# Attention stage of a three-stage kernel: one 516-column scan per direction in place of four of 128, and transposed products with unpadded values

## Chip, cores and metric

One core of a Trainium2 chip runs the whole program in one launch. The metric is the device time of one execution in microseconds (us). PE is TensorE, PEld its weight loads, DVE VectorE, ACT ScalarE, POOL GpSimd, SP SyncE, which issues most DMAs.

## What is computed

Gated linear attention for 4 batches of 8 heads, 768 steps, head size 48, in fp32; its output rows go through a greedy capacity router with 8 experts (a ReLU block each), then through a squared-ReLU block. Only the attention stage and the router's logits are touched.

```python
for t in range(S):
    state = alpha[:, :, t, :, None] * state + einsum('bhd,bhe->bhde', k[:, :, t], v[:, :, t])
    y[:, :, t] = einsum('bhd,bhde->bhe', q[:, :, t], state)
x = y.transpose(0, 2, 1, 3).reshape(B * S, H * D)
logits = x @ w_gate
```

## The kernel before

Time is cut into chunks of C = 128 steps, NC = 6 per batch, B = 4 batches: 24 chunks. The 8 heads lie as NP = 4 pairs; the two heads of a pair (HH = 2) stand in partitions 0 to 47 and 64 to 111, so R = 112 rows, with a gap of 16 between, and the four pairs follow each other in the columns. Per chunk:

- VectorE scans alpha backwards (`scan_rest`, L607, into `rest`: the product from each step to the chunk's end), takes the reciprocal of its first column (L610), and scans forwards from it (`scan_start`, L616, over `a_sb` itself). Each is one scan per pair, 4 x 128 columns.
- GpSimd multiplies k by the shifted `rest` (`scale_k`, L416) and q by the forward products (`scale_q`, L412), and multiplies the state (`next_state`, L423).
- TensorE forms scores (L925; contraction over one head's 48 rows), transposes k (L931), forms the products of q with the state (L939), of k and v for the state (L946), and of masked scores and v (L958). For L958 the scores are stationary and v streams, padded with the other head's 48 zero columns, so that `y_ps` holds time in rows and 2 x 48 columns per pair.
- VectorE masks the scores (`mask`, L624, one per head of the pair) and adds k v to the state (`add_kv`, L635 and L637).
- ScalarE copies y to `x_row` (L525), which SyncE stores (L328); TensorE transposes it in three blocks of 128 (L906), ScalarE copies that to `x_col` (L519), and TensorE multiplies it with the router's weights (L912).

The order on each engine is written out by hand. VectorE runs one chunk ahead in its scans: `scan_rest`, `scan_start` of chunk c + 1, masks of c, `add_kv` of c. GpSimd: `scale_k`, `scale_q` of c + 1, `next_state` of c. In the last batch each chunk carries one piece of weights too: `high_fixed` on ScalarE (L506), and `low_fixed` on GpSimd (L430, "low piece") behind `next_state`. SyncE loads chunk c of the next batch when y of chunk c is done. In `attention` of TensorE the order is scores, transposes of k, transposes of the last chunk's x, products with the state, k v, the last chunk's logits, products with v. A matmul of fp32 shows as two passes in the profile.

## Time and profile before

| what | value |
|---|---|
| time, median of 3 runs | 950.26 us |
| lowest and highest run | 946.77, 951.88 us |
| profiled execution: span from first to last instruction | 951.8 us |
| busy: PE, DVE, POOL, ACT | 862.6, 613.7, 304.9, 281.6 us |

The page gives no other time for the profiled execution than its span; it is the number that the prediction's sum starts from. The busy times are sums over the whole program; the attention stage, the first fifth of it, has a balance of its own, so it is read by stretches of time. A timeline row gives start, length, engine, line, operation, what it writes and reads, and a count where neighbours are merged; in brackets stands how long the engine idled before it and what ended that.

### The profile page before, as it was taken

The numbers are of one execution on the slowest core, as the hardware profiler recorded it, in microseconds if no ns is written. First come the engines' busy times: TensorE is split into PE (matmuls) and PEld (weight loads), VectorE is DVE, ScalarE is ACT, GpSimd is POOL, SyncE is SP. The second block draws the span as 40 slices with busy tenths as digits, with TensorE's granted clock in tenths as the row PEclk, the third lists the DMA queues.
The fourth block names the chain that finished last, engine by engine and source line by source line (L and its number), as shares of the span: only waits on it lengthen the run. The fifth ranks groups of instructions, "written<-read, shape, count | busy, mean of one in ns | idle before, by whom it ended". The sixth has DMA issues, their size and how long they took to land.

```text
span 951.8 us, 18794 instructions
## 1 busy us (share of the span) xinstructions
PE 862.6 (91%) x6536; PEld 811.6 (85%) x6536; DVE 613.7 (64%) x1402; ACT 281.6 (30%) x525; POOL 304.9 (32%) x285
## 2 busy tenths in 40 slices
PE   4999988813399999999999999999999999999996
PEld 4988987812298999999999899988999999999995
DVE  8889999487766755775576558556755763353210
ACT  1212222220313341343225123513432252344332
POOL 5444456450102430342035113402430251242132
PEclk9979997755599999999999999999999999999998
DMA  6766553220400220040012002300310230031000
GB/s 158 188 204 159 154 149 94 91 68 1 157 1 2 85 99 0 25 127 29 0 66 91 25 0 69 113 0 0 115 66 0 65 92 25 1 122 61 1 1 25
DMA packets 50166, 65.02 MB, mean 68 GB/s; under 512 B 30160, under 2 KB 33232, under 8 KB 50128
## 3 DMA queue, kind: packets, MB, share of 16 engines
q1 hardware_dynamic: 47056, 55.08, 19.5%
q0 software_dynamic: 3072, 9.44, 3.1%
q8 instruction: 23, 0.38, 0.2%
q14 instruction: 15, 0.12, 0.0%
HBM read 55.06 MB, written 9.44 MB: 68 GB/s over the span
## 4 chain that ended last, share of the span: by engine, by line
PE 77%; DVE 15%; issue 4%; POOL 1%; DMA 1%; ACT 0%; SPq 0%; DVEq 0%; ACTq 0%; POOLq 0%
PE bank L1016 16%; PE bank L1018 14%; PE bank L1017 14%; PE bank L1093 8%; PE bank L1094 7%; PE bank L1095 7%; PE bank L976 5%; DVE rest L607 5%; DVE a_sb L616 3%; DVE probs L624 2%; PE bank L958 2%; DVE ge L721 1%; PE bank L925 1%; PE bank L1026 1%; PE bank L999 1%
## 5 line engine op out<-in xcount | busy, mean ns | idle before, releaser
L478 POOL TENSOR_TENSOR h_lo<-sq_h,h_hi 128x384 fp32r<-128x384 f32 x128 | 141.1, 1103 | 457.9 <-ACT h_hi L573 457.9
L852 DVE SCALAR_TENSOR_TENSOR sq_h<-bank,relu_h 128x384 f32<-128x384 f32 x128 | 71.2, 556 | 126.5 <-ACT relu_h L568 121.9
L1016 PE MATMUL bank<-x_hi,wi_hi 128*128 128x384 f32 x384 | 132.4, 345 | 0.4 <-DVE x_lo L846 0.4
L1093 PE MATMUL bank<-wo_hi,h_hi 128*128 128x384 f32 x384 | 132.5, 345 | 0.0
L1018 PE MATMUL bank<-x_hi,wi_lo 128*128 128x384 f32 x384 | 129.6, 337 | 0.0
L1017 PE MATMUL bank<-x_lo,wi_hi 128*128 128x384 f32 x384 | 129.3, 337 | 0.0
L1094 PE MATMUL bank<-wo_lo,h_hi 128*128 128x384 f32 x384 | 129.1, 336 | 0.0
L1095 PE MATMUL bank<-wo_hi,h_lo 128*128 128x384 f32 x384 | 128.9, 336 | 0.0
L573 ACT CAST h_hi<-sq_h 128x384 fp32r<-128x384 f32 x128 | 65.7, 513 | 150.4 <-DVE sq_h L852 146.3
L568 ACT ACTIVATE relu_h<-bank 128x384 f32<-128x384 f32 x128 | 62.5, 489 | 98.7 <-PE bank L1018 98.7
L560 ACT ACTIVATE h_hi<-bank 128x384 fp32r<-128x384 f32 x64 | 31.5, 492 | 173.0 <-PE bank L1018 173.0
L976 PEld LDWEIGHTS bank<-ge,best 128*8 128x8 bf16 x1344 | 42.3, 87 | 42.5 <-DVE ge L721 31.6
L976 PE MATMUL bank<-ge,best 128*8 128x63 bf16 (+1 forms) x1344 | 50.7, 189 | 28.1 <-DVE ge L721 27.9
L1016 PEld LDWEIGHTS bank<-x_hi,wi_hi 128*128 128x128 f32 x384 | 72.1, 188 | 2.0 <-issue 1.0
L1093 PEld LDWEIGHTS bank<-wo_hi,h_hi 128*128 128x128 f32 x384 | 72.1, 188 | 1.0 <-POOL h_lo L478 0.2
L1094 PEld LDWEIGHTS bank<-wo_lo,h_hi 128*128 128x128 f32 x384 | 72.2, 188 | 0.0
L1017 PEld LDWEIGHTS bank<-x_lo,wi_hi 128*128 128x128 f32 x384 | 72.2, 188 | 0.0
L1095 PEld LDWEIGHTS bank<-wo_hi,h_lo 128*128 128x128 f32 x384 | 72.1, 188 | 0.0
L1018 PEld LDWEIGHTS bank<-x_hi,wi_lo 128*128 128x128 f32 x384 | 72.1, 188 | 0.0
L1016 PE MATMUL bank<-x_hi,w_hi 128*128 128x384 f32 x192 | 68.7, 358 | 1.2 <-DVE x_lo L835 1.2
L841 DVE SCALAR_TENSOR_TENSOR h_lo<-bank,h_hi 128x384 fp32r<-128x384 f32 x64 | 35.1, 556 | 52.5 <-ACT h_hi L560 46.9
L1016 PE MATMUL bank<-h_hi,w_hi 128*128 128x384 f32 x192 | 66.7, 348 | 0.0
(158 smaller groups left out, 1710.5 us busy)
## 6 DMA issues: line engine op xcount, KB each, us to landing
raw<-in_w SPq DMA_DIRECT2D x48, 512.0 KB, 4.3
a_sb<-in_alpha SPq DMA_DIRECT2D x48, 96.0 KB, 2.3
k_sb<-in_k SPq DMA_DIRECT2D x48, 96.0 KB, 2.3
q_sb<-in_q SPq DMA_DIRECT2D x48, 96.0 KB, 2.3
v_sb<-in_v SPq DMA_DIRECT2D x48, 96.0 KB, 2.7
x_rows<-x_row SPq DMA_DIRECT2D x24, 192.0 KB, 1.9
raw<-in_w_in SPq DMA_DIRECT2D x6, 512.0 KB, 4.1
raw<-in_w_out SPq DMA_DIRECT2D x6, 512.0 KB, 3.6
```

What stands on the lines that cost most here:

```text
L478: gp.tensor_tensor(h_lo[:, (FB1 + m) % NB, :], sq_h[:, m % 2, :], h_hi[:, (FB1 + m) % NB, :].bitcast(fp32), ALU.subtract).then_inc(s_sqlo, 1)
L568: sc.activation(relu_h[:, m % 2, :], h_ps[(DB + FB1 + m) % NB][:, 0:CAP], ACT.Relu).then_inc(s_relu, 1)
L573: sc.copy(h_hi[:, (FB1 + m) % NB, :], sq_h[:, m % 2, :]).then_inc(s_sqhi, 1)
L607: last = V.tensor_tensor_scan(rest[:, c % 2, p, ::-1], back, back, 1.0, ALU.mult, ALU.bypass)
L852: V.scalar_tensor_tensor(sq_h[:, m % 2, :], h_ps[(DB + FB1 + m) % NB][:, 0:CAP], 0.0, relu_h[:, m % 2, :], ALU.max, ALU.mult).then_inc(s_f ...
L976: last = T.matmul(count_ps[0:E, 0:cands], best[:, c, :], ge[:, c, 0:cands], start=(c == 0), stop=(c == NT - 1))
L1016: T.matmul(ps, w_hi, m_hi_, start=start, stop=False)
L1017: T.matmul(ps, w_hi, m_lo_, start=False, stop=False)
L1018: return T.matmul(ps, w_lo, m_hi_, start=False, stop=stop)
L1093: T.matmul(ps, h_hi[:, o, toks], wo_hi[:, cols], start=(m == 0), stop=False)
L1094: T.matmul(ps, h_hi[:, o, toks], wo_lo[:, cols], start=False, stop=False)
L1095: last = T.matmul(ps, h_lo[:, o, toks], wo_hi[:, cols], start=False, stop=(m == FB2 - 1))
```

## The change

- Each pair's columns get one more, the gap column (G = 129), so a direction is one scan of NP x G = 516 columns. Alpha is 0 there (padded on the host, and cleared by GpSimd in the 16 gap rows) and the added operand is 1 (`one_at_gap`), or forwards the next pair's reciprocal (`inv_at`), which restarts the product. The forward scan writes a tile of its own, `fwd`.
- In the products with v, v is stationary (48 columns) and the scores stream (128 columns); the result `yt_ps` has a head's features in rows and 4 x 128 time columns. The products with the state are turned round in the same way, and at a batch's first chunk four products with zeros stand in their place.
- v is loaded as it lies, 384 columns, with one DMA. The state has 112 columns per pair for 96.
- ScalarE copies `yt_ps` straight to `x_col` (112 x 512). The logits take four products with 112 rows for three with 128. Rows for the store come from four transposes of `x_col`, one chunk later, and SyncE stores them after the next loads.

Cut to what matters:

```diff
+    G = C + 1
...
-            a_sb = sb("a_sb", [R, NC, NP, C], fp32, early)
-            v_sb = sb("v_sb", [C, NC, NP, HH, PD], fp32, early)
-            rest = sb("rest", [R, 2, NP, C], fp32, early)
-            inv_all = sb("inv_all", [R, NP, 1], fp32, early)
+            a_sb = sb("a_sb", [R, NC, NP * G], fp32, early)
+            v_sb = sb("v_sb", [C, NC, DM], fp32, early)
+            rest = sb("rest", [R, 2, NP * G], fp32, early)
+            fwd = sb("fwd", [R, 2, NP * G], fp32, early)
+            one_at_gap = sb("one_at_gap", [R, NP * G], fp32, early)
+            inv_at = sb("inv_at", [R, 1 + NP * G], fp32, early)
...
-            state = sb("state", [R, 2, NP, PD], fp32, early)
-            state_t = sb("state_t", [R, NP, PD], fp32, early)
+            state = sb("state", [R, 2, NP, R], fp32, early)
+            state_t = sb("state_t", [R, NP, R], fp32, early)
...
-            x_col = sb("x_col", [P, DB, C], fp32, early)
-            wg = sb("wg", [P, DB, WIDE], fp32, early)
+            x_col = sb("x_col", [R, W], fp32, early)
+            wg = sb("wg", [R, NP, WIDE], fp32, early)
...
-        y_ps, kt_ps, kv_ps, xt_ps, count_ps, logit_ps = bank[2:8]
+        yt_ps, kt_ps, kv_ps, xt_ps, count_ps, logit_ps = bank[2:8]
...
+        def by_pair(x):
...
+            return x.rearrange("r (p g) -> r p g", p=NP)
...
-                for dst, src in ((a_sb, aT), (k_sb, kT), (q_sb, qT)):
+                for hh in range(HH):
+                    s = aT[bass.ds(b, 1), c, hh].rearrange("o d p t -> (o d) (p t)")
+                    sp.dma_start(a_sb[H1 * hh:H1 * hh + D, c, :], s).then_inc(s_first_a if first else s_in[c], 16)
+                for dst, src in ((k_sb, kT), (q_sb, qT)):
...
-                        sp.dma_start(dst[H1 * hh:H1 * hh + D, c, :, :], s).then_inc(
-                            s_first_a if first and dst is a_sb else s_in[c], 16)
-                rows_v = v[bass.ds(b, 1), c].rearrange("o t (p h d) -> (o t) p h d", p=NP, h=HH)
-                for hh in range(HH):
-                    sp.dma_start(v_sb[:, c, :, hh, hh * D:(hh + 1) * D], rows_v[:, :, hh]).then_inc(s_in[c], 16)
+                        sp.dma_start(dst[H1 * hh:H1 * hh + D, c, :, :], s).then_inc(s_in[c], 16)
+                sp.dma_start(v_sb[:, c, :], v[bass.ds(b, 1), c].rearrange("o t m -> (o t) m")).then_inc(s_in[c], 16)
...
+            sp.wait_ge(s_gap_a, 2)
...
-            sp.wait_ge(s_gap_a, 2)
+            sp.wait_ge(s_gap_a, 4)
...
                 for c in range(NC):
-                    store_rows(b, c)
...
+                    store_rows(b, c)
...
-            gp.memset(a_sb[32:64, 0:1], 1.0).then_inc(s_gap_a, 1)
-            gp.memset(a_sb[32:64, 1:NC], 1.0).then_inc(s_gap_a, 1)
+            gp.memset(by_pair(a_sb[32:64, 0])[:, :, 0:C], 1.0).then_inc(s_gap_a, 1)
+            gp.memset(by_pair(a_sb[32:64, 0])[:, :, C:G], 0.0).then_inc(s_gap_a, 1)
...
+            gp.memset(one_at_gap[:], 0.0).then_inc(s_cst, 1)
+            gp.memset(inv_at[:], 0.0).then_inc(s_cst, 1)
+            pool.wait_ge(s_cst, 1)
+            gp.memset(by_pair(one_at_gap[:])[:, :, C:G], 1.0).then_inc(s_cst, 1)
+            pool.wait_ge(s_cst, 3)
+            every = a_sb[32:64, 1:NC].rearrange("r c (p g) -> r (c p) g", p=NP)
+            gp.memset(every[:, :, 0:C], 1.0).then_inc(s_gap_a, 1)
+            gp.memset(every[:, :, C:G], 0.0).then_inc(s_gap_a, 1)
+            pool.wait_ge(s_gap_a, 4)
...
                 need(pool, s_scan, b * NC + c + 1)
-                gp.tensor_tensor(q_sb[:, c], q_sb[:, c], a_sb[:, c], ALU.mult).then_inc(s_q, 1)
+                gp.tensor_tensor(q_sb[:, c], q_sb[:, c], by_pair(fwd[:, c % 2])[:, :, 0:C], ALU.mult).then_inc(s_q, 1)
...
                 need(pool, s_rest, b * NC + c + 1)
-                gp.tensor_tensor(k_sb[:, c, :, 0:C - 1], k_sb[:, c, :, 0:C - 1], rest[:, c % 2, :, 1:C],
-                                 ALU.mult).then_inc(s_k, 1)
+                gp.tensor_tensor(k_sb[:, c], k_sb[:, c], by_pair(rest[:, c % 2])[:, :, 1:G], ALU.mult).then_inc(s_k, 1)
...
-                                 rest[:, (c + 1) % 2, :, 0:1].to_broadcast([R, NP, PD]), ALU.mult).then_inc(s_state, 1)
+                                 by_pair(rest[:, (c + 1) % 2])[:, :, 0:1].to_broadcast([R, NP, R]), ALU.mult
+                                 ).then_inc(s_state, 1)
...
+            def columns(i):
...
+                need(act, s_y, i + 1)
+                need(act, s_logit, i)
+                need(act, s_xt, i)
+                sc.copy(x_col[:], yt_ps[0:R, 0:W]).then_inc(s_xc, 1)
...
+            def rows(b, c):
...
+                need(act, s_xt, b * NC + c + 1)
+                need(act, s_store[c % 2], 16 * (b * (NC // 2) + c // 2))
+                sc.copy(x_row[:, c % 2, :].rearrange("t (p h d) -> t p h d", p=NP, h=HH),
+                        xt_ps[:].rearrange("t (p h r) -> t p h r", p=NP, h=HH)[:, :, :, 0:D]).then_inc(s_xr, 1)
...
+                    if c > 0 or not first:
+                        columns(i - 1)
...
                     if c > 0 or not first:
-                        need(act, s_xt, i)
-                        need(act, s_logit, i - 1)
-                        sc.copy(x_col[:], xt_ps[:, 0:DM].rearrange("p (a r) -> p a r", a=DB)).then_inc(s_xc, 1)
+                        rows(b, c - 1)
...
-                    need(act, s_y, i + 1)
-                    need(act, s_store[c % 2], 16 * (b * (NC // 2) + c // 2))
-                    need(act, s_xt, i - 1)
-                    sc.copy(x_row[:, c % 2, :], y_ps[:, 0:DM]).then_inc(s_xr, 1)
...
-            sc.copy(x_col[:], xt_ps[:, 0:DM].rearrange("p (a r) -> p a r", a=DB)).then_inc(s_xc, 1)
+            columns(NT - 1)
+            rows(B - 1, NC - 1)
...
+                    dve.wait_ge(s_cst, CST0)
...
                 need(dve, s_k, b * NC + c)
-                for p in range(NP):
-                    back = a_sb[:, c, p, ::-1]
-                    last = V.tensor_tensor_scan(rest[:, c % 2, p, ::-1], back, back, 1.0, ALU.mult, ALU.bypass)
-                last.then_inc(s_rest, 1)
+                V.tensor_tensor_scan(rest[:, c % 2, ::-1], a_sb[:, c, ::-1], one_at_gap[:, ::-1], 0.0, ALU.mult, ALU.add
+                                     ).then_inc(s_rest, 1)
                 need(dve, s_rest, b * NC + c + 1)
-                V.reciprocal(inv_all[:], rest[:, c % 2, :, 0:1]).then_inc(s_inv, 1)
+                V.reciprocal(inv_at[:, 0:NP * G:G], rest[:, c % 2, 0:NP * G:G]).then_inc(s_inv, 1)
...
                 need(dve, s_inv, b * NC + c + 1)
-                for p in range(NP):
-                    last = V.tensor_tensor_scan(a_sb[:, c, p, :], a_sb[:, c, p, :], a_sb[:, c, p, :],
-                                                inv_all[:, p], ALU.mult, ALU.bypass)
-                last.then_inc(s_scan, 1)
+                V.tensor_tensor_scan(fwd[:, c % 2], a_sb[:, c], inv_at[:, 1:1 + NP * G], inv_at[:, 0:1], ALU.mult, ALU.add
+                                     ).then_inc(s_scan, 1)
...
-                    cols = slice(D * hh, D * hh + D)
-                    kv = kv_ps[rows, 0:NP * PD].rearrange("p (a n) -> p a n", a=NP)[:, :, cols]
+                    cols = slice(H1 * hh, H1 * hh + D)
+                    kv = kv_ps[rows, 0:NP * PD].rearrange("p (a n) -> p a n", a=NP)[:, :, D * hh:D * hh + D]
...
-            for hh in range(HH):
-                other = (1 - hh) * D
-                V.memset(v_sb[:, :, :, hh, other:other + D], 0.0).then_inc(s_gap_q, 1)
...
-            def x_columns(i, slot_):
-                need(pe, s_xr, i)
-                need(pe, s_xc, i - 1)
-                for db in range(DB):
-                    last = T.transpose(xt_ps[:, db * C:(db + 1) * C], x_row[:, slot_, db * P:(db + 1) * P], ident[:])
+            def x_rows(i):
+                need(pe, s_xr, i - 1)
+                need(pe, s_xc, i)
+                for p in range(NP):
+                    last = T.transpose(xt_ps[:, p * P:p * P + R], x_col[:, p * C:(p + 1) * C], ident[0:R, 0:R])
...
                 need(pe, s_xc, i)
-                for db in range(DB):
-                    last = T.matmul(logit_ps[:, bass.ds((i - 1) * E, WIDE)], x_col[:, db, :], wg[:, db, :],
-                                    start=(db == 0), stop=(db == DB - 1))
+                for p in range(NP):
+                    last = T.matmul(logit_ps[:, bass.ds((i - 1) * E, WIDE)], x_col[:, p * C:(p + 1) * C], wg[:, p, :],
+                                    start=(p == 0), stop=(p == NP - 1))
...
-                    if c > 0 or not first:
-                        x_columns(i, (c + 1) % 2)
-                    need(pe, s_xr, i)
+                    need(pe, s_xc, i)
...
                         need(pe, s_state, b * KV + c)
-                        for p in range(NP):
-                            T.matmul(y_ps[:, p * PD:(p + 1) * PD], q_sb[:, c, p, :], state[:, c % 2, p, :],
-                                     start=(p == 0), stop=False)
+                    for p in range(NP):
+                        T.matmul(yt_ps[0:R, p * C:(p + 1) * C], state[:, c % 2, p, :] if c > 0 else one_at_gap[:, 0:R],
+                                 q_sb[:, c, p, :], start=(p == 0), stop=False)
+                    if c > 0 or not first:
+                        x_rows(i)
...
                         for p in range(NP):
-                            both = v_sb[:, c, p].rearrange("t h (g d) -> t (h g) d", d=D)[:, 0::HH + 1, :]
...
-                                            both, start=(p == 0), stop=(p == NP - 1))
+                                            v_sb[:, c, p * PD:(p + 1) * PD], start=(p == 0), stop=(p == NP - 1))
...
-                    if first and c == 0:
-                        pe.wait_ge(s_gap_q, 5 + HH)
-                    for hh in range(HH):
-                        need(pe, s_prob, HH * i + hh + 1)
-                        for p in range(NP):
-                            last = T.matmul(y_ps[:, p * PD:(p + 1) * PD], probs[:, c % 2, hh, p, :], v_sb[:, c, p, hh],
-                                            start=(c == 0 and hh == 0 and p == 0), stop=(hh == HH - 1 and p == NP - 1))
+                    need(pe, s_prob, HH * (i + 1))
+                    for p in range(NP):
+                        for hh in range(HH):
+                            last = T.matmul(yt_ps[H1 * hh:H1 * hh + D, p * C:(p + 1) * C],
+                                            v_sb[:, c, p * PD + hh * D:p * PD + (hh + 1) * D], probs[:, c % 2, hh, p, :],
+                                            start=False, stop=(p == NP - 1))
...
-            x_columns(NT, (NT - 1) % 2)
+            x_rows(NT)
...
-        "in_q": by_columns(q), "in_k": by_columns(k), "in_alpha": by_columns(alpha),
+        "in_q": by_columns(q), "in_k": by_columns(k),
+        "in_alpha": np.pad(by_columns(alpha), [(0, 0)] * 5 + [(0, 1)]),
...
```

VectorE, second chunk of the first batch; `rest` is the backward scan, `a_sb` or `fwd` the forward one. Before:

```order
L607 SCALAR_TENSOR_TENSOR rest<-a_sb 112x128 x4
L610 RECIPROCAL inv_all<-rest 112x4
L616 SCALAR_TENSOR_TENSOR a_sb<-a_sb,inv_all 112x128 x4
L624 TENSOR_TENSOR probs<-bank,causal 128x512 x2
L637 TENSOR_TENSOR state_t<-bank,state 48x4x48 x2
```

and with the change:

```order
L633 SCALAR_TENSOR_TENSOR rest<-a_sb,one_at_gap 112x516
L636 RECIPROCAL inv_at<-rest 112x4
L641 SCALAR_TENSOR_TENSOR fwd<-a_sb,inv_at 112x516
L648 TENSOR_TENSOR probs<-bank,causal 128x512 x2
L661 TENSOR_TENSOR state_t<-bank,state 48x4x48 x2
```

Each group of four scans is a single one; masks, reciprocal and state add stand where they stood.

TensorE in the third chunk. Before:

```order
L925 MATMUL bank<-q_sb,k_sb 128x128 x8
L931 MATMUL bank<-ident,k_sb 128x112 x4
L906 MATMUL bank<-ident,x_row 128x128 x3
L939 MATMUL bank<-state,q_sb 128x96 x4
L946 MATMUL bank<-v_sb,k_rows 112x96 x4
L912 MATMUL bank<-wg,x_col 128x96 x3
L958 MATMUL bank<-v_sb,probs 128x96 x8
```

and with the change:

```order
L946 MATMUL bank<-q_sb,k_sb 128x128 x8
L952 MATMUL bank<-ident,k_sb 128x112 x4
L958 MATMUL bank<-q_sb,state 112x128 x4
L927 MATMUL bank<-ident,x_col 128x112 x4
L966 MATMUL bank<-v_sb,k_rows 112x96 x4
L933 MATMUL bank<-wg,x_col 128x96 x4
L976 MATMUL bank<-probs,v_sb 48x128 x8
```

The transposes of x (L906, now L927) moved behind the products with the state, and the widths and counts of L906, L912, L939 and L958 changed.

SyncE at the second chunk of the first batch. Before:

```order
L328 DMA x_rows<-x_row 128x384
L320 DMA a_sb<-in_alpha 48x512 x2
L320 DMA k_sb<-in_k 48x512 x2
L320 DMA q_sb<-in_q 48x512 x2
L324 DMA v_sb<-in_v 128x4x48 x2
```

and with the change:

```order
L327 DMA a_sb<-in_alpha 48x516 x2
L331 DMA k_sb<-in_k 48x512 x2
L331 DMA q_sb<-in_q 48x512 x2
L332 DMA v_sb<-in_v 128x384
L336 DMA x_rows<-x_row 128x384
```

The store of a chunk's rows now follows the loads in each turn, and v is one DMA.

## Rows read from the trace of the kernel before

**Rows 1.** Busy time by stretches: length, busy (instructions) of PE, PEld, DVE, ACT, POOL; clock; DMA

```profile
54.00:63.00 9.00, 8.94 (x51) 8.14 (x51) 6.33 (x15) 1.49 (x3) 2.76 (x3) 0.52 0.48 122
99.70:132.90 33.20, 31.50 (x307) 29.76 (x307) 32.50 (x66) 6.75 (x15) 16.20 (x15) 1.00 0.60 156
```

**Rows 2.** VectorE in order of time: start, length, line, operation, count [wait before]

```profile
126.30 1.29 DVE L624 TENSOR_TENSOR probs<-bank,causal 128x512 f32<-128x512 f32 x2
...
128.25 1.99 DVE L607 TENSOR_TENSOR_SCAN rest<-a_sb 112x128 f32<-112x128 f32 x4
...
130.49 2.43 DVE L616 TENSOR_TENSOR_SCAN a_sb<-a_sb,inv_all 112x128 f32<-112x128 f32 x4
132.95 1.29 DVE L624 TENSOR_TENSOR probs<-bank,causal 128x512 f32<-128x512 f32 x2
...
138.10 1.25 DVE L624 TENSOR_TENSOR probs<-bank,causal 128x512 f32<-128x512 f32 x2
```

**Rows 3.** VectorE in order of time, start of the program

```profile
7.17 1.61 DVE L616 TENSOR_TENSOR_SCAN a_sb<-a_sb,inv_all 112x128 f32<-112x128 f32 x4
...
12.94 1.37 DVE L607 TENSOR_TENSOR_SCAN rest<-a_sb 112x128 f32<-112x128 f32 x4 [1.74 <-POOL cand_no L449]
```

**Rows 4.** GpSimd in order of time, same round as rows 2

```profile
128.49 0.83 POOL L423 TENSOR_TENSOR state<-state_t,rest 112x384 f32<-112x384 f32 x1 [0.78 <-DVE state_t L637]
130.42 1.09 POOL L416 TENSOR_TENSOR k_sb<-k_sb,rest 112x508 f32<-112x508 f32 x1 [1.09 <-DVE rest L607]
```

**Rows 5.** All engines in order of time, first round with a low piece

```profile
140.02 4.28 DVE L607 TENSOR_TENSOR_SCAN rest<-a_sb 112x128 f32<-112x128 f32 x4
140.07 1.00 POOL L423 TENSOR_TENSOR state<-state_t,rest 112x384 f32<-112x384 f32 x1 [0.53 <-DVE state_t L635]
...
141.03 2.35 POOL L430 TENSOR_TENSOR wi_lo<-raw,wi_hi 128x1024 fp32r<-128x1024 f32 x1
...
146.91 1.29 DVE L624 TENSOR_TENSOR probs<-bank,causal 128x512 f32<-128x512 f32 x2
```

**Rows 6.** Scans by line: shortest/median/longest in ns, first and last start

```profile
L607 DVE TENSOR_TENSOR_SCAN rest<-a_sb x96: 360/399/3309, 5.6 to 171.5; 112x128 f32<-112x128 f32 x96
...
L616 DVE TENSOR_TENSOR_SCAN a_sb<-a_sb,inv_all x96: 450/453/1303, 7.2 to 174.0; 112x128 f32<-112x128 f32 x96
...
L800 DVE TENSOR_TENSOR_SCAN run<-tot x8: 207/208/209, 238.5 to 833.4; 128x24 f32<-128x24 f32 x8
```

**Rows 7.** TensorE in order of time, one chunk at the full clock

```profile
71.49 1.16 PE L925 MATMUL bank<-q_sb,k_sb 48*128 48x128 f32 x16
72.58 0.60 PE L931 MATMUL bank<-ident,k_sb 112*128 112x112 f32 x4
73.02 0.49 PE L906 MATMUL bank<-ident,x_row 128*128 128x128 f32 x3
73.35 1.03 PE L939 MATMUL bank<-state,q_sb 112*128 112x96 f32 x8
74.22 0.95 PE L946 MATMUL bank<-v_sb,k_rows 128*112 128x96 f32 x8
75.00 0.83 PE L912 MATMUL bank<-wg,x_col 128*128 128x96 f32 x6
75.67 1.95 PE L958 MATMUL bank<-v_sb,probs 128*128 128x96 f32 x16
77.55 0.71 PE L925 MATMUL bank<-q_sb,k_sb 48*128 48x128 f32 x8
```

**Rows 8.** TensorE in order of time, last chunk, at the low clock

```profile
177.21 2.08 PE L925 MATMUL bank<-q_sb,k_sb 48*128 48x128 f32 x16
...
182.85 3.62 PE L958 MATMUL bank<-v_sb,probs 128*128 128x96 f32 x16
```

**Rows 9.** SyncE's DMA issues in order of time: loads of v, a store

```profile
9.27 1.22 SPq L324 DMA_DIRECT2D v_sb<-in_v  x2
...
129.96 0.39 SPq L328 DMA_DIRECT2D x_rows<-x_row  x1
```

More of the change, by code:

```diff
@@ L42, in gla_greedy_moe_ffn_kernel @@
     KV = NC - 1
+    CST0 = 3
     WIDE = HH * D
@@ L339, in _ @@
                 if c == 1:
-                    sp.dma_start(wg[:, :, 0:E], w_gate.rearrange("(t p) e -> p t e", p=P)).then_inc(s_wg, 16)
+                    rows_g = w_gate.rearrange("(p h d) e -> h d p e", p=NP, h=HH)
+                    for hh in range(HH):
+                        sp.dma_start(wg[H1 * hh:H1 * hh + D, :, 0:E], rows_g[hh]).then_inc(s_wg, 16)
             def load_fixed(n):
@@ L672, in _ @@
             dve.wait_ge(s_logit, NT)
-            dve.wait_ge(s_cst, 15)
+            dve.wait_ge(s_cst, CST0 + 15)
             flat = key_hi[:].rearrange("p t e -> p (t e)")
```

14 lines of the change are left out of this document (6 added, 8 removed).

## The prediction, made before the changed kernel had run

> **What bounds the kernel now.** I read the busy time by stretches first, then VectorE, GpSimd and TensorE in order of time, then single operations. The attention stage ends near 190 us of the span; the change touches nothing behind it, so what follows stays. In the warm stretch from 99.7 to 132.9 us VectorE is busy 32.50 of 33.20 us, TensorE 31.50, GpSimd 16.20 [rows 1]. Two engines are nearly full, and VectorE is the one that never rests. Its round from mask to mask is 132.95 - 126.30 = 6.65 us; over a batch's last chunk, which has no state to build, it is 138.10 - 132.95 = 5.15 us [rows 2]. Of the 23 intervals between the masks of two chunks eleven are of the first kind and three of the second, four hold a low piece of GpSimd's (one of these at the low clock), and the other five are at the start or bound by a TensorE on its low clock.
>
> VectorE is not at arithmetic all that time. Four forward scans without company take 1.61 us [rows 3], yet 2.43 us in the round [rows 2]: GpSimd's multiply of k, 1.09 us, began 0.07 us ahead of them [rows 4], and they end at 132.92, 1.41 us behind its end at 131.51. So 0.20 us of a scan's start is hidden in such a wait. The four `rest` scans take 1.37 us alone [rows 3] and 1.99 in the round [rows 2], with the state multiply of 0.83 us inside them [rows 4]. **Scans and GpSimd's multiplies take turns**, and what becomes of the turns decides this case. Where a low piece follows the state multiply, one scan stood through both, 1.00 and 2.35 us: the group took 4.28 us, and GpSimd did not let VectorE in between its two instructions [rows 5].
>
> **The scans.** Eight scans of 128 become two of 516. What 516 costs no row shows. A scan of 24 elements takes 0.208 us, one of 128 takes 0.399 (median of `rest`) or 0.453 (forward) [rows 6]. The slopes are 1.84 and 2.36 ns per element, so 516 gives 0.208 + 492 x 1.84 ns = 1.11 us for `rest` and 1.37 us forward, 2.48 together. The lower end is the shortest `rest` scan, 0.360 us: slope 1.46 ns, 0.93 us. The upper end is the dearest row as it stands, 0.453 x 516 / 128 = 1.83 us. I take the slopes, which come from the same operation at two lengths.
>
> **The round afterwards**, from the start of the `rest` scan, which VectorE issues as soon as it has added the state:
> - The scan ends at 1.11; the state multiply behind it gets its turn 0.20 us before that, at 0.91. Before, it slipped in between two short scans; that gap is gone.
> - It has 448 columns for 384: 0.83 x 448 / 384 = 0.97, to 1.88.
> - The multiply of k needs only `rest`, which is there, and follows at once, as the low piece does in rows 5: 1.10 (512 columns for 508), to 2.98. The reciprocal lies under this.
> - The forward scan ends 1.37 - 0.20 = 1.17 later, at 4.15; the masks start 0.03 later (132.92 to 132.95).
> - Masks and state add up to the next `rest` scan stay: 128.25 - 126.30 = 1.95 [rows 2].
>
> Together 6.13 us for 6.65: 0.52 us a round, **5.7 us for eleven**. Over a batch's last chunk there is no state multiply: 1.11 + 0.08 (gap ahead of the multiply of k, an estimate from the 0.07 above) + 1.10 + 1.17 + 0.03 + 1.21 (two masks, an estimate) = 4.70 for 5.15; 0.45 x 3 = 1.4 us. With a low piece, mask to mask: 1.92 (140.02 - 138.10) + 0.91 + 0.97 + 2.35 + 1.10 + 1.17 + 0.03 = 8.45, for 146.91 - 138.10 = 8.81 [rows 2, 5]; three at the full clock, 1.1 us.
>
> **TensorE.** Its chunk is 77.55 - 71.49 = 6.06 us. By starts, the products with v take 1.88 us for 16 passes, logits 0.67 for 6, transposes of x 0.33 for 3, state products 0.87 for 8 [rows 7]. Now the stationary v has 48 columns, and the two heads go to different output partitions. The nearest row is the scores, 16 passes of 128 columns in two halves of the input rows, 72.58 - 71.49 = 1.09 us; the upper end is today's 1.88. I take 1.1. Logits become 8 passes (0.89), the transposes 4 (0.44), and the state products load 112 and stream 128 columns for 128 and 96 (0.93). Sum: 6.06 - 0.78 + 0.22 + 0.11 + 0.06 = 5.67 us, under 6.13, so VectorE stays the bound. The products with v now wait for both masks, 0.6 us later than for one, which eats most of their 0.78. ScalarE's copy of y to `x_col` is what state products, transposes and logits wait for; its copies take 6.75 us for 15, 0.45 each [rows 1], and scores and transposes of k, 73.02 - 71.49 = 1.53 us, cover it. At a batch's last chunk only the scores do. The state is ready about when TensorE comes to it, and VectorE asks for the products of v with k about 1 us after they end. The extra products at c = 0 wait for no state.
>
> At the low clock TensorE is the bound: from 54 to 63 us the granted clock was 0.52, near its level of 1.2 GHz [rows 1], and the products with v took 3.62 us against 2.08 for scores [rows 8]. Such a chunk saves 1.5 there and pays twice the additions above: 0.75 net. Four such chunks (two after 58 us, one after 164, the last) give 3.0 us. At the stage's end one transposing step leaves the chain of the logits and a product of four replaces one of three: 0.2.
>
> **The start.** VectorE reaches chunk 1 at 12.94 us [rows 3], when its loads are in. v's two issues took 1.22 us, one store of the same 128 x 384 takes 0.39 [rows 9], and two v loads stand ahead of that point: 1.7 us of SyncE's queue goes. GpSimd clears three new tiles first, which delays the clearing of `a_sb` by somewhat over 1 us; SyncE waits for it beside VectorE's last clearing, which ends later. TensorE then has eight passes more in the first chunk (some 1.7 us at the low clock, 0.87 doubled) and 1.5 us less for v. I take 1.8 us, with 0 and 3 as ends. The clearing of the gaps of `v_sb` leaves idle time only. On SyncE the store moves behind the next chunk's seven loads and, in the last batch, the weight load stands behind the store; that load serves a piece three chunks on, and x is read only after the stage: nothing. The DMA engines are busy 0.60 of the time [rows 1], and one run of 384 values for many of 48 only helps: nothing.
>
> **Sum**: 5.7 + 1.4 + 1.1 + 3.2 + 1.8 = 13.2 us. Against the profiled execution (span 951.8; the highest run is 951.88, so little lies around it) that is 938.6 us. The median of the runs is 1.6 lower; I say 938.
>
> **Rivals.**
> - *VectorE gets in between two multiplies* (17%). The forward scan then ends at 1.88 + 1.17 = 3.05, the multiplies of k and q lie under masks and state add, and TensorE's 5.7 us bounds the round: 0.95 x 11 = 10.5 for 5.7 us, and some 1.5 us more in the low-piece rounds: 932 us. Rows 5 speak against it. The Trainium skill, SBUF — State Buffer, "Who interferes with whom", has the later instruction block until the first finishes; by that rule this rival is the outcome, as the waiting scan would be next. The trace disagrees: the wait in rows 5 outlasted the first multiply by all of the second.
> - *TensorE becomes the bound* (20%): the products with v don't overlap and stay at 1.88. Its chunk is then 6.06 + 0.39 + 0.1 for one more change of shape (an estimate) = 6.55; the eleven rounds give 1 us, low-clock chunks lose 0.75 each, start and low pieces give 2: 951 us, no change. Against it stand the scores, which share the array already. The Trainium skill, TensorEngine Tiling (Array Packing), "Key Properties", has a change of tiling mode drain the engine. The trace has such a change around each group of scores, within the 1.09 us.
> - *Long scans are no cheaper; slower than before* (8%). At 1.83 us each the round is 1.63 + 0.97 + 1.10 + 1.63 + 0.03 + 1.95 = 7.31: 0.66 x 11 = 7.3 us more, 2.2 and 2.5 more in the other two kinds, less 4 for start and low-clock chunks: 960 us. It decides from 3.2 us for both scans on (13.2 us over 18 rounds is 0.73 above 2.48). The slopes speak against it.
> - *The clock falls more often* (10%). A chunk's TensorE work of 5.7 us doubles to 11.4 where the round is 6.1; one or two such chunks more leave 943 to 949, three 954. TensorE's share of the round, 5.67 of 6.13, is that of 6.06 in 6.65, so little speaks for it.
>
> **How the numbers follow.** My forecast has 45%, between 934 and 944 by the ends of scan and start. The range takes in the first rival and nearly all of the second: 930 to 951. A measurement can tell 0.5%, 4.8 us, from no change. Faster by more: forecast, first rival, and parts of the clock's and the second's cases, 0.70; within it 0.18; slower 0.12.
>
> **What would show it.** Right: a `rest` scan near 1.1; a forward scan that ends 1.2 us behind a multiply of k that touches a state multiply; masks 6.1 us apart; products with v near 1.1 a chunk; a stage that ends near 177. Wrong: a forward scan between state and k multiplies (first rival), masks that wait for scores (second), scans of 1.6 without company (third), more of the stage at a clock near 0.5 than the four chunks above (fourth).

## The result, and the profile after

The changed kernel takes 912.39 us (median of 4 runs, 912.13 to 912.8) against 951.07 us of the kernel before in the same rounds: ratio 0.9605, 95% interval 0.9575 to 0.9634. It is 38.7 us faster; 13 were forecast, and the range ended at 930.

| what | before | after |
|---|---|---|
| span of the profiled execution | 951.8 us | 910.4 us |
| first mask starts | 16.81 | 14.86 |
| last mask starts | 179.34 | 145.01 |
| router's first key copy (the stage's end) | 190.14 | 150.57 |
| from there to the end | 761.7 | 759.8 |

The 41.4 us of span, from the starts of the masks of the 24 chunks:

| intervals from mask to mask | before, sum | after, sum | gain | forecast |
|---|---|---|---|---|
| up to the first mask | 16.81 | 14.86 | 1.95 | 1.8 |
| 11 of the ordinary round | 72.7 | 60.2 | 12.5 | 5.7 |
| 3 behind a batch's last chunk | 16.1 | 16.5 | -0.4 | 1.4 |
| 3 with a low piece, full clock before | 26.5 | 22.0 | 4.4 | 1.1 |
| the other 6 (start, low clock, stage end) | 47.2 | 31.3 | 15.9 | 3.0 |
| last mask to the router | 10.8 | 5.6 | 5.2 | 0.2 |
| behind the stage | 761.7 | 759.8 | 1.9 | 0 |

One round after, all engines in order of time (TensorE's weight loads and the DMA issues, which stand between, left out):

```profile
101.05 1.29 DVE L648 TENSOR_TENSOR probs<-bank,causal 128x512 f32<-128x512 f32 x2
...
101.79 0.94 PE L966 MATMUL bank<-v_sb,k_rows 128*112 128x96 f32 x8
101.96 1.18 POOL L431 TENSOR_TENSOR q_sb<-q_sb,fwd 112x512 f32<-112x512 f32 x1
...
102.56 1.06 PE L933 MATMUL bank<-wg,x_col 112*128 112x96 f32 x8
102.77 0.72 DVE L661 TENSOR_TENSOR state_t<-bank,state 48x192 f32<-48x192 f32 x2 [0.43 <-PE bank L966]
...
103.52 1.23 DVE L633 TENSOR_TENSOR_SCAN rest<-a_sb,one_at_gap 112x516 f32<-112x516 f32 x1
...
103.55 1.08 PE L976 MATMUL bank<-probs,v_sb 128*48 128x128 f32 x16
103.77 1.72 POOL L441 TENSOR_TENSOR state<-state_t,rest 112x448 f32<-112x448 f32 x1 [0.63 <-DVE state_t L661]
...
104.56 1.16 PE L946 MATMUL bank<-q_sb,k_sb 48*128 48x128 f32 x16
...
105.00 1.57 DVE L641 TENSOR_TENSOR_SCAN fwd<-a_sb,inv_at 112x516 f32<-112x516 f32 x1
105.45 2.11 POOL L435 TENSOR_TENSOR k_sb<-k_sb,rest 112x512 f32<-112x512 f32 x1
...
106.61 0.69 DVE L648 TENSOR_TENSOR probs<-bank,causal 128x512 f32<-128x512 f32 x1
```

Read GpSimd and VectorE together. The forward scan is issued at 105.00, while the state multiply runs (to 105.49). It ends at 106.57, and the multiply of k, 1.18 us without company, shows 2.11: the scan ran first, the multiply of k stood behind it. The masks follow at 106.61, 5.56 us behind the last ones. VectorE now stands idle, 0.43 us, for TensorE's products of v with k (L966), and TensorE leaves no gap: the scores follow the products with v at 104.56, 1.01 us behind their start. **TensorE bounds the round**; this is the first rival, not the forecast.

Cheaper scans are the smaller part of what shortened VectorE's own round. Without company the new scans take 1.17 and 1.41 us, the four short ones took 1.37 and 1.61 [rows 3]: 0.4 us less. Where TensorE is not the bound, in the second round of a batch, VectorE has no gap and its masks stand 5.16 us apart, for 6.65: 1.5 us less. The other 1.1 us is time that scans stood waiting for GpSimd's multiplies. Such a round, VectorE in order of time:

```profile
52.36 1.29 DVE L648 TENSOR_TENSOR probs<-bank,causal 128x512 f32<-128x512 f32 x2
...
55.92 1.57 DVE L641 TENSOR_TENSOR_SCAN fwd<-a_sb,inv_at 112x516 f32<-112x516 f32 x1
57.52 1.29 DVE L648 TENSOR_TENSOR probs<-bank,causal 128x512 f32<-128x512 f32 x2
```

The scans by line (shortest, median, longest in ns), `rest` first:

```profile
L633 DVE TENSOR_TENSOR_SCAN rest<-a_sb,one_at_gap x24: 1169/1233/1979, 5.7 to 136.0; 112x516 f32<-112x516 f32 x24
```

The forward scan:

```profile
L641 DVE TENSOR_TENSOR_SCAN fwd<-a_sb,inv_at x24: 1411/1574/3893, 7.1 to 137.5; 112x516 f32<-112x516 f32 x24
```

A round with a low piece, VectorE and GpSimd in order of time:

```profile
114.03 1.92 POOL L441 TENSOR_TENSOR state<-state_t,rest 112x448 f32<-112x448 f32 x1 [0.62 <-DVE state_t L659]
...
115.47 3.89 DVE L641 TENSOR_TENSOR_SCAN fwd<-a_sb,inv_at 112x516 f32<-112x516 f32 x1
...
115.91 2.35 POOL L449 TENSOR_TENSOR wi_lo<-raw,wi_hi 128x1024 fp32r<-128x1024 f32 x1
...
118.22 2.10 POOL L435 TENSOR_TENSOR k_sb<-k_sb,rest 112x512 f32<-112x512 f32 x1
```

Here the scan does not get in behind the state multiply: it stands through the low piece too, as in [rows 5], and gets in behind that.

Busy time by stretches; the first is one where [rows 1] had a clock of 0.52:

```profile
54.00:63.00 9.00, 9.00 (x109) 8.20 (x109) 8.31 (x12) 2.42 (x5) 8.08 (x6) 1.00 1.00 294
```

Longer stretches, same columns:

```profile
24.00:60.00 36.00, 36.00 (x409) 33.27 (x406) 33.37 (x46) 10.09 (x19) 30.77 (x19) 1.00 0.82 235
60.00:96.00 36.00, 36.00 (x419) 33.14 (x419) 33.77 (x44) 10.19 (x19) 30.33 (x19) 1.00 0.72 210
...
120.00:144.00 24.00, 20.15 (x210) 18.02 (x212) 22.91 (x25) 7.72 (x13) 24.00 (x15) 0.93 0.35 111
```

TensorE is never idle from 24 to 96 us, its granted clock stays at 1.00, and the only one of these stretches below it lies among the low pieces. There TensorE waits for the masks (busy 20.15 of 24.00 us), and VectorE for its turns with GpSimd, whose records, these waits included, fill 24.00 of 24.00. The DMA engines are busy all of the time from 54 to 63, behind three loads of weights that SyncE issued at 50.61; in the long stretches their share is 0.82 and 0.72, for 0.67 and 0.68 before.

### The profile page after: what moved, and what is told of

Same layout as the page of the kernel before. It is cut to its first block, busy times and chain, and to the rows that moved or that the text cites. A ratio compares the mean times of both kernels' runs of the same rounds, so it can differ in the third digit from the quotient of the medians.

```text
span 910.4 us, 18812 instructions
## 1 busy us (share of the span) xinstructions
PE 833.1 (92%) x6640; PEld 781.2 (86%) x6640; DVE 584.5 (64%) x1256; ACT 286.6 (31%) x525; POOL 338.1 (37%) x290
## 2 busy tenths in 40 slices
DMA packets 28293, 65.05 MB, mean 71 GB/s; under 512 B 5216, under 2 KB 11360, under 8 KB 28256
## 4 chain that ended last, share of the span: by engine, by line
PE 86%; DVE 7%; POOL 3%; issue 2%; DMA 1%; ACT 0%; SPq 0%; DVEq 0%
PE bank L1035 17%; PE bank L1037 15%; PE bank L1036 15%; PE bank L1112 8%; PE bank L1113 7%; PE bank L1114 7%; PE bank L995 5%; PE bank L946 2%; PE bank L976 2%; PE bank L958 2%; PE bank L933 2%; DVE ge L742 1%; PE bank L966 1%; PE bank L1045 1%; PE bank L1018 1%
```

## The experiments

Every time stands beside the kernel before in the same rounds: 950.61 us for e1 to e4, 953.68 for e5 to e8, 951.82 for e9 to e12. What compares two variants is their own medians and their masks. Of longer edits the lines that matter are shown.

**e1 and e2: each half alone.** e1 is the kernel before with only the long scans (the new tiles stand where the weights' low parts come later, v stays padded and is loaded twice). e2 is the changed kernel with its scans cut again. The edit of e2 (one direction), then that of e1 (the other):

```diff
-                V.tensor_tensor_scan(fwd[:, c % 2], a_sb[:, c], inv_at[:, 1:1 + NP * G], inv_at[:, 0:1], ALU.mult, ALU.add
-                                     ).then_inc(s_scan, 1)
+                for p in range(NP):
+                    pair = slice(p * G, p * G + C)
+                    last = V.tensor_tensor_scan(fwd[:, c % 2, pair], a_sb[:, c, pair], inv_at[:, 1 + p * G:1 + p * G + C],
+                                                inv_at[:, p * G:p * G + 1], ALU.mult, ALU.add)
+                last.then_inc(s_scan, 1)
```

```diff
-                for p in range(NP):
-                    back = a_sb[:, c, p, ::-1]
-                    last = V.tensor_tensor_scan(rest[:, c % 2, p, ::-1], back, back, 1.0, ALU.mult, ALU.bypass)
-                last.then_inc(s_rest, 1)
+                V.tensor_tensor_scan(rest[:, c % 2, ::-1], a_sb[:, c, ::-1], one_at_gap[:, ::-1], 0.0, ALU.mult, ALU.add
+                                     ).then_inc(s_rest, 1)
```

> The kernel before with the single scans of 516 columns and their tiles alone; products with v, padded values, copies and store as before. Theory A (two engines near full, the slower one sets the round, and a TensorE that never waits keeps its clock): VectorE's round falls to 5.1 us, TensorE's 6.06 us stays, so masks come 6.1 us apart in place of 6.65, 6 us for eleven rounds; low-piece rounds fall from 8.8 to about 7.4 (4 to 5 us); TensorE waits less and its clock should fall less often, up to 10 us more: 928 to 938 us. Theory B (the scans bring nearly all of the 38 us): 912 to 918. Theory C (the scans matter little, the products bring it): 947 to 951.

> The changed kernel with four scans per direction again (129 columns backwards, 128 forwards), all else as changed. Theory A: VectorE bounds the round again at 6.5 to 6.7 us, TensorE has 5.56 us of work and waits, its clock falls at some places as before: 938 to 948 us. Theory B: the same, near 947. Theory C: 912 to 918.

e1: 925.85 us, ratio 0.9726 (0.9667 to 0.9786). e2: 946.50 us, ratio 0.9956 (0.9922 to 0.999). So of 38.2 us the scans alone give 24.8 (Theory A had 13 to 23, so it was too low) and all the rest alone 4.1; 9.3 come only with both. The masks say why. In e1 they stand 6.06 us apart, TensorE's old chunk to the hundredth; in e2 6.73 to 6.86, longer than before: VectorE is the bound, and its `rest` group, which has the larger state multiply inside, takes 2.11 us for 1.97, the forward group 2.52 for 2.42. The shorter products pay only where TensorE is the bound, and it is that only with the long scans: 5.56 for 6.06 us.

**e3: the order of the prediction.** One wait puts the forward scan behind the multiply of k:

```diff
                 need(dve, s_inv, b * NC + c + 1)
+                need(dve, s_k, b * NC + c + 1)
```

> The changed kernel with one wait more: the forward scan waits until GpSimd's multiply of k is done, which is the order that the prediction assumed. Its own sum for such a round is 6.13 us (now 5.56). If that step of the prediction was mis-sized only by this order: masks 6.1 to 6.3 us apart, 0.6 to 0.7 us more in some 14 rounds, 921 to 927 us. If the order does not matter because TensorE bounds the round anyway: 912 to 914 us.

934.94 us, ratio 0.9819 (0.9759 to 0.9878): 22.5 us above the changed kernel. VectorE and GpSimd in order of time:

```profile
68.39 1.23 DVE L633 TENSOR_TENSOR_SCAN rest<-a_sb,one_at_gap 112x516 f32<-112x516 f32 x1
68.63 1.73 POOL L441 TENSOR_TENSOR state<-state_t,rest 112x448 f32<-112x448 f32 x1 [0.87 <-DVE state_t L662]
...
70.32 1.18 POOL L435 TENSOR_TENSOR k_sb<-k_sb,rest 112x512 f32<-112x512 f32 x1
...
71.61 1.29 DVE L642 TENSOR_TENSOR_SCAN fwd<-a_sb,inv_at 112x516 f32<-112x516 f32 x1 [1.77 <-POOL k_sb L435]
...
72.93 1.29 DVE L649 TENSOR_TENSOR probs<-bank,causal 128x512 f32<-128x512 f32 x2
```

The round is 6.50 us, for 6.13 in the prediction (a semaphore's way and a scan that starts only then make up the rest). The eleven ordinary rounds sum to 71.4 us for 60.2, 11.2 of the 22.5; the four low-piece rounds, 8.80 for 7.35, are 5.8 more. The expectation, 921 to 927, had 0.6 to 0.7 us in some 14 rounds, which was too little. That 934.94 lies near the forecast of 938 is in part luck: against the kernel before, these eleven rounds gain 1.3 us for the 5.7 forecast, and the six intervals at the start, the low clock and the stage's end gain 7.9 for 3.0.

**e4: TensorE filled.** The kernel before with products whose result nothing reads (identity by mask, 96 columns, three a chunk, six at the program's first chunk and at each batch's last) ahead of the products with v.

```diff
+                    for n in range(6 if first and c == 0 else 6 if c == KV else 3):
+                        T.matmul(count_ps[:, 0:PD], ident[:], causal[:, 0:PD], start=True, stop=True)
```

> The kernel before with 3 products of two constants (6 where the chunk is a batch's last or the program's first) into an unused bank ahead of the products with v, that is, in the time in which TensorE waits for the masks; they are work on top and change no result. Theory A: the granted clock stays at its upper level in the attention stage, the rounds at the low clock (intervals of 9.6, 8.8, 7.5 and 9.9 us) come down to those of their kind, and the stage ends 8 to 15 us sooner: 936 to 943 us. If the clock had no part: 951 to 955 us, as the extra products cost up to 0.1 us a round.

945.62 us, ratio 0.9955 (0.9922 to 0.9987). The rounds stay near VectorE's 6.7 us, and the clock that fell twice before is held, by stretches of e4:

```profile
24.00:60.00 36.00, 35.63 (x352) 34.32 (x351) 33.78 (x70) 6.53 (x14) 17.07 (x16) 1.00 0.70 187
60.00:96.00 36.00, 35.83 (x359) 34.30 (x357) 35.22 (x72) 7.39 (x16) 16.98 (x16) 1.00 0.72 193
```

The kernel before had 0.92 and 0.94 in these. So the falls cost it about 5 us (the interval has 1.2 to 7.4), net of the fill, less than the 8 to 15 expected; in this trace the stage ends 7.5 us sooner. What lets the clock fall these rows don't tell: e3 had TensorE busy 32.12 of 36.00 us from 24 to 60, less than before (34.34), at a clock of 1.00.

**e5: is it the instruction that was ready first?** My first theory of the turns was that the low piece keeps VectorE out since it was ready long before, and the multiply of k was not.

```diff
+                if n < NC - 2:
+                    need(pool, s_rest, (B - 1) * NC + n + 3)
```

> The changed kernel; GpSimd's low piece also waits until VectorE has ended the rest scan of chunk c + 1, as the multiply of k does, so that it is no longer ready when the state multiply begins. Theory of the queued instruction (an instruction of GpSimd that only became ready after its predecessor had begun lets a waiting VectorE scan in first; one that was ready long before does not): the forward scan now runs between the state multiply and the low piece, and its record is near 1.6 us for 3.9; rounds with a low piece stay within 0.6 us of 7.35, since the multiplies of k then follow the low piece and the masks wait less; time 910 to 915 us. Rival, the low piece is held on to because of its size or its place (it belongs to another kind of work) and not because it was ready: the forward scan stays at 3.9 us and nothing else moves.

912.9 us, and the forward scan stayed at 3.89, with the low piece ready only while the state multiply ran. VectorE in order of time:

```profile
114.25 1.23 DVE L635 TENSOR_TENSOR_SCAN rest<-a_sb,one_at_gap 112x516 f32<-112x516 f32 x1
...
115.73 3.89 DVE L643 TENSOR_TENSOR_SCAN fwd<-a_sb,inv_at 112x516 f32<-112x516 f32 x1
```

GpSimd:

```profile
114.29 1.92 POOL L441 TENSOR_TENSOR state<-state_t,rest 112x448 f32<-112x448 f32 x1 [0.63 <-DVE state_t L661]
116.18 2.35 POOL L451 TENSOR_TENSOR wi_lo<-raw,wi_hi 128x1024 fp32r<-128x1024 f32 x1
```

That theory is dead: the low piece waits for the very scan that the multiply of k waits for, and the outcome differs.

**e6: v loaded twice** in runs of 48 values, into the unpadded tile; the rest as changed.

```diff
-                sp.dma_start(v_sb[:, c, :], v[bass.ds(b, 1), c].rearrange("o t m -> (o t) m")).then_inc(s_in[c], 16)
+                rows_v = v[bass.ds(b, 1), c].rearrange("o t (p h d) -> (o t) p h d", p=NP, h=HH)
+                for hh in range(HH):
+                    sp.dma_start(v_sb[:, c, :].rearrange("t (p h d) -> t p h d", p=NP, h=HH)[:, :, hh], rows_v[:, :, hh]
+                                 ).then_inc(s_in[c], 16)
```

> The changed kernel, with v loaded by two DMAs in runs of 48 values, as before the change, into the unpadded tile. Theory (the loads lie under other work once the stage runs, and only SyncE's issues ahead of chunk 1 count at the start): first masks up to 1.5 us later, nothing elsewhere: 912 to 914.5 us. Rival (the one load with runs of 384 values carries a part of the saving, through DMA traffic that VectorE or TensorE wait for): rounds longer than 5.56 us, 917 us or more.

920.99 us (917.55 to 923.01): 8.6 us above the changed kernel; a cost that I had put at nothing is there, as the rival had it, though the ordinary rounds stay at 5.56 us. 1.5 us of it are the start (first mask 16.34 for 14.86). 5.4 us are one interval, 10.94 us. All engines in order of time:

```profile
57.57 0.48 ACT L541 COPY x_row<-bank 128x384 f32<-128x384 f32 x1 [2.37 <-DMA x_rows<-x_row]
...
60.50 0.62 SPq L339 DMA_DIRECT2D x_rows<-x_row  x1
...
68.67 0.40 SPq L339 DMA_DIRECT2D x_rows<-x_row  x1
...
73.45 0.48 ACT L541 COPY x_row<-bank 128x384 f32<-128x384 f32 x1 [7.13 <-DMA x_rows<-x_row]
73.83 0.59 ACT L535 COPY x_col<-bank 112x512 f32<-112x512 f32 x1
...
74.47 2.04 PE L961 MATMUL bank<-q_sb,state 112*112 112x128 f32 x8 [3.15 <-ACT x_col L535]
...
78.77 0.72 DVE L664 TENSOR_TENSOR state_t<-bank,state 48x192 f32<-48x192 f32 x2 [5.81 <-PE bank L969]
```

ScalarE's copy for the store waits 7.13 us for an earlier store out of the same buffer, the one issued at 68.67. Its data had been copied by 58.05 (the first row), so SyncE came to it 10.6 us later; in the changed kernel the same store goes out 3.5 us behind its copy (52.99 + 0.48, issued at 56.99). The store stands behind the next chunk's loads in SyncE's order, and SyncE issues one DMA after the other, nearly without a gap from 44 to 69 us: v's two loads take 1.22 us of its time and the single one 0.43, at a round of 5.56 us. Only the last 4.8 of the 7.13 us are the store's way from issue to landing. How much of the rest of the delay is the 50181 packets in place of 28293 is not shown. `x_col` is copied behind it on ScalarE, TensorE waits for `x_col`, and comes back at its low clock (2.04 us for 1.04). The store that serves no one in the stage stops all of it.

**e12: the same two loads with four scans per direction** (the edits of e6 and e2 together).

> Four scans per direction as in e2, with v loaded by two DMAs of 48-value runs as before the change. Theory (the single load is worth something only where the stage is short enough for DMA traffic to show, as in e6): 946 to 949 us, near e2. Rival (the single load is worth some 8 us anywhere, so that the turned products without it give nothing or cost): 952 us or more.

945.16 us, with one load (e2) 946.50. Nothing: where rounds are 6.8 us long SyncE catches up. Its second store goes out 9.7 us behind its copy (29.24 to 38.89), its sixth 1.3 (57.84 to 59.12). The single load carries 8.6 us of the result, but only in the short stage, and with the stores behind the loads: e1, with two loads and the stores ahead of them, has no such wait at rounds of 6.06 us.

**e7 and e8: the products with zeros.** e7 makes them in the first batch only; e8 never, and VectorE clears the bank once. Where they are left out, the first product with v starts the sum.

```diff
-                    for p in range(NP):
+                    for p in range(NP if c > 0 or first else 0):
```

and in e8

```diff
+            V.memset(yt_ps[0:R, 0:W], 0.0).then_inc(s_gap_q, 1)
-                    for p in range(NP):
+                    for p in range(NP if c > 0 else 0):
```

> The changed kernel; the four products with zeros at c = 0 are made in the first batch only, and at the three other batch starts the first product with v starts the sum. Theory (TensorE bounds the stage): each of three rounds is 0.5 to 0.9 us shorter, 1.5 to 2.7 us in all: 909.5 to 911 us. Rival (VectorE or GpSimd bound those rounds, as the prediction had it): no change, 912.4 us.

> The changed kernel without any products with zeros: VectorE clears the sum's bank once, and the first product with v starts the sum at every c = 0. It tells what the extra products of the first chunk do to the granted clock, which rises at 15 us after the change and at 27 us before it. Theory A (they fill TensorE's first chunks and so bring the clock up early): the clock rises later than 15 us and the masks of chunks 1 and 2 come 2 to 4 us later, less 1.5 to 2.7 us of saved passes at the other batch starts: 911 to 914 us. Theory B (the clock rises early because the long scans and the shorter chunk let TensorE's work follow without gaps): it still rises near 15 us: 908.5 to 911 us.

e7: 912.15 us, the same as the changed kernel; the three rounds kept their 5.45 to 5.56 us, and e7's VectorE shows why:

```profile
74.38 1.29 DVE L648 TENSOR_TENSOR probs<-bank,causal 128x512 f32<-128x512 f32 x2
75.59 1.97 DVE L633 TENSOR_TENSOR_SCAN rest<-a_sb,one_at_gap 112x516 f32<-112x516 f32 x1
77.59 0.18 DVE L636 RECIPROCAL inv_at<-rest 112x4 f32<-112x4 f32 x1
77.81 2.20 DVE L641 TENSOR_TENSOR_SCAN fwd<-a_sb,inv_at 112x516 f32<-112x516 f32 x1
79.94 1.26 DVE L648 TENSOR_TENSOR probs<-bank,causal 128x512 f32<-128x512 f32 x2
```

There VectorE has no gap; it is the bound, with the turns that it waits for. The `rest` scan, 1.23 alone, waits for the multiply of q, and the forward scan for that of k. e8: 913.69 us (912.04 to 916.37), within theory A's 911 to 914, but the masks of chunks 1 and 2 came 0.7 and 0.9 us later (20.66 for 19.95, 26.04 for 25.11), not 2 to 4. Much of even that may be chance: e9, whose first batch is that of the changed kernel, has 20.47 and 25.63. TensorE in e8, then in the changed kernel:

```profile
14.96 1.81 PE L967 MATMUL bank<-v_sb,k_rows 128*112 128x96 f32 x8 [0.62 <-ACT k_rows L549]
16.70 1.80 PE L977 MATMUL bank<-probs,v_sb 128*48 128x128 f32 x16
18.43 1.16 PE L947 MATMUL bank<-q_sb,k_sb 48*128 48x128 f32 x16
```

The changed kernel:

```profile
13.56 1.74 PE L958 MATMUL bank<-q_sb,one_at_gap 112*112 112x128 f32 x8
15.13 0.94 PE L966 MATMUL bank<-v_sb,k_rows 128*112 128x96 f32 x8
```

The products of v with k take 1.81 us in e8 and 0.94 in the changed kernel, twice as long, as between the two levels of the clock, 1.2 and 2.4 GHz. (The clock column shows 1.00 for both at the start; only the durations tell.) The zero products fill a gap of 0.62 us, and with them the durations fall to the full clock's some 3 us earlier. Without them they fall near 18 us: later than 15, as theory A had it, but at next to no cost, and still ahead of the kernel before, which has low-clock durations until 26. So neither theory held whole.

**e9 to e11: rows, size or type.** e9 makes four low pieces for 112 of 128 rows (rows 96 to 127 of these pieces are zeroed behind the stage). e10 and e11 add one multiply of 512 columns behind each state multiply of three batches, with 128 rows and with 112.

```diff
+                r = 112 if n < NC - 2 else P
+                gp.tensor_tensor(lo[0:r], raw[0:r, n % SLOTS, :], hi[0:r].bitcast(fp32), ALU.subtract).then_inc(s_fix, 1)
```

```diff
+                many = causal[0:128].unsqueeze(1).to_broadcast([128, NP, C])
+                gp.tensor_tensor(wi_lo[0:128, 0:W].rearrange("p (a t) -> p a t", a=NP), many, many,
+                                 ALU.mult).then_inc(s_extra, 1)
```

> The changed kernel; four low pieces of the last batch (the three behind a state multiply at the full rate and the first one) are made for 112 rows in place of 128, so 16 rows of the low part are left at zero: a clearing after the stage, a few us of GpSimd's, puts that in. After e5 the theory is: what decides between a waiting VectorE scan and GpSimd's next instruction is the number of rows. The state has 112 rows; of the next instruction's rows those that the state multiply doesn't have can begin before it ends, and then the pair of reads is never free between the two. By that theory a low piece of 112 rows lets the forward scan in before it, as the multiply of k (112 rows) does: forward scan near 1.6 us for 3.9 in these rounds. Rival 1: the type or the size of the low piece decides (1024 columns, fp32r written): forward scan stays at 3.9 us. The rounds stay near 7.35 us by both, since GpSimd's four instructions and the two scans exclude each other and fill it; time 912 to 916 us with the clearing.

> The changed kernel; behind each state multiply of the first three batches GpSimd makes one multiply more, of 512 columns and 128 rows, between it and the multiply of k. By the theory of the rows it begins before the state multiply ends and the forward scan waits for both: 2.6 to 2.8 us for 1.57, and gets in ahead of the multiply of k. Masks then wait for it, so the rounds are longer than those with 112 rows. By the rival (type or size of the instruction decides; this one has the size and types of the multiply of k) the forward scan stays near 1.6 us, as with 112 rows. Round: GpSimd 0.9 + 1.1 + 1.0 + 1.2 and the two scans' 2.2, 6.4 us for 5.56, in both.

> The same with 112 rows: by both theories the forward scan follows the state multiply, near 1.6 us, and the extra multiply follows the scan. If the forward scan here stands at 2.6 us or more, the theory of the rows falls.

e9: 915.96 us, clearing included; the rounds stayed at 7.36, but the first of the four fell to 5.01 and the last interval rose from 3.56 to 5.96. GpSimd in order of time:

```profile
114.55 1.92 POOL L442 TENSOR_TENSOR state<-state_t,rest 112x448 f32<-112x448 f32 x1 [0.63 <-DVE state_t L664]
116.43 3.30 POOL L451 TENSOR_TENSOR wi_lo<-raw,wi_hi 112x1024 fp32r<-112x1024 f32 x1
```

VectorE:

```profile
115.98 1.57 DVE L646 TENSOR_TENSOR_SCAN fwd<-a_sb,inv_at 112x516 f32<-112x516 f32 x1
```

Same place, columns and types; 16 rows fewer, and the scan gets in: 1.57 for 3.89 us, the low piece behind it 3.30 for 2.35. It did so in all four places; with 128 rows the scan lost in all four, in the changed kernel and in e5 to e8, e10 and e11. Rival 1 is dead. But e10 (923.36 us) sets a limit: its multiply of 128 rows and 512 columns let the scan in, 1.66 us, near e11's (921.89 us, 1.57), where the theory of the rows expected 2.6 to 2.8. And in e10 a scan later in the round lost a turn in every second round (3.02 us) that it wins in e11 (2.10), between two multiplies of 112 rows. GpSimd of e10 in order of time:

```profile
70.81 1.18 POOL L432 TENSOR_TENSOR q_sb<-q_sb,fwd 112x512 f32<-112x512 f32 x1
71.95 0.94 POOL L442 TENSOR_TENSOR state<-state_t,rest 112x448 f32<-112x448 f32 x1
```

VectorE of e10:

```profile
70.95 3.02 DVE L641 TENSOR_TENSOR_SCAN rest<-a_sb,one_at_gap 112x516 f32<-112x516 f32 x1
```

Rounds of 7.03 and 5.13 us alternate there; e11's ordinary rounds have 6.03. So rows are shown to decide for the low piece, and not to decide alone; what else decides stays open.

## Why the prediction was wrong, step by step

- **The scans** were right: 1.17 to 1.23 us (`rest`) and 1.41 (forward) without company, for 1.11 and 1.37. The slope between two lengths of the same operation priced a length four times as long within 3 to 11%.
- **The step that failed** is "the multiply of k follows at once, as the low piece does in rows 5". The forward scan gets in between; e3 restores the forecast order and costs 22.5 us. I took one observed pair, of an instruction with 128 rows and 1024 columns, for a rule about any two. The first rival had the right mechanism and named its consequence, TensorE's chunk as the bound. The Trainium skill, SBUF — State Buffer, "Who interferes with whom", says that whoever issues first gets the pair; the regular round agrees (scan 1.57 us), the low piece does not (3.89). The Trainium skill, GPSIMD Engine Reference, "Instruction dispatch", has eight cores that each work on their own 16 partitions. By it, the core whose 16 rows the state multiply lacks could begin the low piece early, so that the pair is never free; that fits e9, and e10's 1.66 where so small a piece would be over in time, but not e10's lost turn. It is argued, not shown. Why GpSimd's multiply of k lets the scan in is not shown either, only that it does.
- **TensorE's terms** were right: 5.56 us a chunk for 5.67, products with v 1.01 for 1.1. The second rival (they stay at 1.88) is dead.
- **Ordinary rounds**: 12.5 us for 5.7. The forecast 6.13 less the 1.10 of the multiply of k is 5.03, below TensorE's chunk, so that chunk (5.56) is the round; the first rival had 10.5. Two of the eleven are shorter, 5.01 and 5.16 us: behind the start of the third batch VectorE bounds them.
- **The first rival was itself too small**, 932 us. It left the low-clock chunks as they were. "Four such chunks give 0.75 each" assumed that the clock falls as before; in fact it doesn't fall until the low pieces, and the other six intervals give 15.9 us and the end 5.2, for 3.2 together. Of the 15.9, two intervals at the start give 5.9, where the forecast had nothing, the two behind 58 us 6.1, the last two 3.9. TensorE stood busy 36.00 of 36.00 us at 1.00. In e4, with the clock held and the old work, the same six sum to 40.5 us for 47.2, and to 31.3 in the changed kernel: 6.7 us of the 15.9 come with the held clock alone, the other 9.1 only with the change. What makes the clock fall stays open.
- **Batch-last chunks**: -0.4 for 1.4. "1.11" for the `rest` scan there overlooked that the multiply of q, pushed back by the scan that got in, now stands in its way (1.97 in the rows of e7).
- **Low-piece rounds**: 4.4 for 1.1. The same step failed in them: the scan gets in behind the low piece, so the multiply of k no longer lies ahead of the masks. The forecast 8.45 less its 1.10 is 7.35, which is what was measured.
- **The single load of v**, "nothing", is worth 8.6 us (e6), of which 1.5 lie in the start, forecast at 1.8 and measured at 1.95. The DMA share of 0.60 was that of the old stage, and the term left out what the second load costs SyncE: a store that stands behind the loads goes out later and later while the round is hardly longer than SyncE's turn.
- **Behind the stage**: 1.9 us for 0; not traced.

## What to carry to other kernels

When two engines are nearly equal, compute the round for both orders in which they can take turns, then ask what the new bound does to the terms that were taken over from the old one: low-clock stretches and hidden issues and traffic are properties of the old balance. Changes to two engines that bound each other are worth less apart (24.8 and 4.1 us) than together (38.2). A pair of instructions that was seen to exclude a third is evidence for that pair in that place only: another pair let it in, and in e10 and e11 even one and the same pair did both. Ask of an engine that only issues DMAs how long its turn is, too, and which copy waits for the last DMA in it.

## What the runs showed of the hardware

- A VectorE scan with two operands in SBUF and a GpSimd multiply exclude each other: the record of each holds the time that it stood waiting for the other (2.11 for 1.18 us, 1.57 for 1.41, 3.30 for 2.35).
- In the regular round a waiting scan gets in behind one GpSimd instruction (1.57 us). Behind a state multiply of 112 rows and ahead of a low piece of 128 rows and 1024 columns it does not (3.89); with 112 rows it does (1.57). In e10 it also lost turns between two multiplies of 112 rows (3.02).
- A scan's price from 24 columns (0.208 us) to 516 is 1.95 ns per column for `rest` (1.169 us) and 2.45 forward (1.411). Between 24 and 128 it is 1.84 and 2.36 by the medians; by the shortest `rest` scan of 128 columns (0.360) it is 1.46.
- With v in two loads (50181 packets for 28293, the same 65.05 MB) SyncE issued a store 10.6 us behind its copy, it landed 4.8 us later, and ScalarE waited 7.13 us for it.
